# Attention on one core: the order of a pair's last transposes and of the copy of its turned unit 6

## The edit

In pairs 0 to 14 PE computes the scores of unit 3 of the next pair before the transposes of unit 6, and not behind them; the transposes of unit 6, `transpose_last`, `spread_rinv` and the transposes of unit 0 of the next pair then stand in a row. ACT copies the turned unit 6 one step later: behind the exponentials of unit 2 of the next pair, and ahead of those of unit 3. The order of DVE is kept.

```diff
@@ block.tensor, pair() @@
                 for u in range(NU):
-                    if before and u == 1:
+                    if before and u == 1 or more and u == NU - 1:
                         next_scores(u)
                         transposes(p, u)
                     else:
@@ block.scalar, pair() @@
                     if u == 1:
                         copy_pT(p, 2)
-                    if u == NU - 2:
+                    if u == (NU - 1 if more else NU - 2):
                         copy_pT(p, NU - 1)
                     if u == NU - 1 and not more:
                         copy_rinv(p)
```

## The program it belongs to

```python
scores = scale * np.matmul(q, k.transpose(0, 1, 3, 2))
s_pos = np.maximum(s, 0.0)
cum = np.cumsum(s_pos, axis=-1)
bias = -(cum[:, :, :, None] - cum[:, :, None, :])
scores = np.where(causal, -1000000000.0, scores + np.minimum(bias, 0.0))
scores = scores - np.max(scores, axis=-1, keepdims=True)
attn = np.exp(scores)
attn = attn / (np.sum(attn, axis=-1, keepdims=True) + 1e-09)
return np.matmul(attn, v).astype(np.float32)
```

## Baseline

| | before |
|---|---|
| median of 3 runs | 719.72 us |
| profiled execution, its own time | 720.58 us |
| its span in the profile | 718.9 us |
| PE busy | 710.9 us (99%) |
| PEld (weight loads) busy | 650.1 us (90%) |
| DVE busy | 434.7 us (60%) |
| ACT busy | 286.4 us (40%) |
| in the attention, 50 to 214 us: PE / DVE / ACT / POOL busy | 162.0 / 117.1 / 134.4 / 143.4 of 164 us |
| granted TensorE clock in that stretch | 1.00 |

### Its profile

One profiled execution on the slowest core, in us unless ns is written; L12 is line 12 of the kernel. 1 busy time (PEld: TensorE's weight loads), 2 busy tenths in 40 slices (PEclk: granted clock), 3 DMA queues, 4 the chain that ended last, 5 costly groups with the idle time before them and its releaser, 6 DMA issues.

```text
span 718.9 us, 12833 instructions
## 1 busy us (share of the span) xinstructions
PE 710.9 (99%) x4694; PEld 650.1 (90%) x4694; DVE 434.7 (60%) x912; ACT 286.4 (40%) x633; POOL 302.0 (42%) x256
## 2 busy tenths in 40 slices
PE   8999999999999999999999999999999999999998
PEld 7788989999989999999999999999888888888886
DVE  4746677777672532487778067663665656565753
ACT  4438888788783222241114111232223223222231
POOL 4955999999969999930000000039100000000000
PEclk9999999999999999999999999999999999999999
DMA  8599788778724836658872078750000000000001
GB/s 255 181 213 311 173 206 214 179 197 198 197 76 187 267 118 250 225 215 243 255 252 70 1 217 255 230 218 17 1 15 29 15 29 15 29 15 29 15 29 45
DMA packets 39765, 102.18 MB, mean 142 GB/s; under 512 B 6577, under 2 KB 16817, under 8 KB 38705
## 3 DMA queue, kind: packets, MB, share of 16 engines
q1 hardware_dynamic: 39728, 101.71, 47.2%
HBM read 74.74 MB, written 22.23 MB: 135 GB/s over the span
## 4 chain that ended last, share of the span: by engine, by line
PE 94%; DVE 2%; DMA 2%; ACT 1%; issue 0%; SPq 0%; POOL 0%; POOLq 0%
PE ps L916 16%; PE ps L978 14%; PE ps L952 14%; PE ps L814 9%; PE ps L933 9%; PE ps L737 6%; PE ps L769 5%; PE ps L877 5%; PE ps L713 3%; PE ps L664 3%; PE ps L714 3%; PE ps L961 2%; DMA kb<-rel_dram 1%; PE ps L783 1%; PE ps L722 1%; PE ps L721 1%
## 5 line engine op out<-in xcount | busy, mean ns | idle before, releaser
L916 PE MATMUL ps<-xs_hi,ring 128*128 128x384 f32 x448 | 114.1, 334 | 0.0
L638 POOL TENSOR_TENSOR st<-st,mhalf 128x1 f32<-128x1 f32 x18 | 9.9, 551 | 190.0 <-DVE st L1412 190.0
L1036 ACT ACTIVATE prob<-prob,nmax 128x128 f32<-128x128 f32 (+2 forms) x144 | 83.3, 581 | 13.4 <-DVE nmax L1299 12.1
L916 PEld LDWEIGHTS ps<-xs_hi,ring 128*128 128x128 f32 x448 | 81.0, 188 | 0.1
L592 POOL TENSOR_TENSOR wb_raw<-wb_raw,g_sb 128x1024 f32<-128x1024 f32 x4 | 9.3, 2318 | 167.0 <-DMA wb_raw<-w_out 167.0
L916 PE MATMUL ps<-xs_lo,ring 128*128 128x384 f32 x224 | 74.8, 334 | 0.0
L1299 DVE CUSTOM_DVE_ANT_0 prob<-ps,maskd 128x128 f32<-128x128 f32 (+3 forms) x128 | 59.6, 486 | 5.6 <-PE ps L714 4.8
L737 PE MATMUL ps<-ident,prob 128*128 128x128 f32 x384 | 59.3, 276 | 0.6 <-ACT prob L1036 0.6
L978 PE MATMUL ps<-wb_hi,zT_hi 128*128 128x512 f32 x144 | 57.5, 399 | 0.0
L1389 DVE TENSOR_REDUCE hneg<-ps 128x1 f32<-128x1024 f32 x18 | 22.1, 1225 | 58.4 <-PE ps L952 58.4
L933 PE MATMUL ps<-abw_main,wo_hi 128*128 128x384 f32 x224 | 56.8, 334 | 0.0
(11 more groups left out here) (172 smaller groups left out, 1819.4 us busy)
## 6 DMA issues: line engine op xcount, KB each, us to landing
ring<-wx_dram SPq DMA_DIRECT2D x56, 512.0 KB, 4.5
qraw<-qT SPq DMA_DIRECT2D x32, 288.0 KB, 4.5
kraw<-kT SPq DMA_DIRECT2D x32, 288.0 KB, 4.5
wx_dram<-wx_out SPq DMA_DIRECT2D x8, 1024.0 KB, 4.0
wx_dram<-wx_out SPq DMA_DIRECT2D x8, 768.0 KB, 4.0
kb<-kst SPq DMA_DIRECT2D x16, 288.0 KB
out<-osb SPq DMA_DIRECT2D x18, 256.0 KB, 2.0
vv<-v_main SPq DMA_DIRECT2D x16, 256.0 KB, 4.5
```

What stands on the lines that cost most here:

```text
L916: mm = e.matmul(ps[:, bank(c, i), 0:NT], x[:, part, ws], y[:, i, k, :], start=(k == 0 and t == 0), stop=(k == 1 and t == 2))
L1036: ins = e.activation(x, x, ACT.Exp, scale=-1.0, bias=nmax[:, s:s + 1], accum_out=rsum[:, par, s:s + 1])
```

## On the chip

New time over old: 1.0174, so slower.

The kernel after takes 732.25 us (median of 4 runs, 730.64 to 733.19); the kernel before took 718.81 us in the same comparison (4 runs, 717.52 to 721.29). The ratio is 1.0174, with a 95% interval of 1.0151 to 1.0197: slower by 13.4 us, and inside the predicted range of 729 to 738 us.

What follows compares the result with a forecast made beforehand. PE was taken to bound the attention and later stages. About 1.2 us idle a pair, less 0.1 for the saved switch, gave about 1.05; fifteen pairs make 15.5 us, 719.7 + 15.5 = 735.2. Predicted 735 us, range 729 to 738.

Steps and rivals of the forecast that it cites:

- PE sets the pace and nothing behind the wait has slack to give back: Attention: DVE and ACT follow PE, so PE's idle time of about 1.2 us a pair is lost, less 0.1 saved.
- The exponentials of unit 2 can't start sooner: ACT, pair's end: they wait for the row maximum DVE begins at 166.90, so start at 167.59 as before, ACT free at 168.19.
- The copy then ends, and unit 0 follows 0.1 us behind: Pair's end: ACT's copy of unit 6 ends at 168.78; unit 0 is turned from about 168.87 instead of 167.79.
- One switch from transposes to scores fewer saves 0.1 us: PE, each pair: first score matmul behind a switch takes 0.26 us, otherwise about 0.17; 1.5 us in 15 pairs could be saved.
- The sum of 15.5 us: Attention: the forecast's total loss, about 1.05 us a pair over fifteen pairs, added to 719.7 us.

## Looking back

### Why the prediction was right

The attention is worked in pairs of heads, and a pair in units 0 to 6. The main cause of the 13.4 us is one wait of TensorE (PE in the profile), once a pair. The transposes of the next pair's unit 0 write the PSUM bank that unit 6 was turned into, and so wait until ACT has copied unit 6 out. The change put that copy behind the exponentials of unit 2, so it started 2.51 us behind the load of unit 5's transposes (171.38 to 173.89) instead of 1.52 us. TensorE's weight loads stood idle 0.91 us, and that pair took 11.26 us instead of 10.36; on average a pair took 11.30. ACT's new order alone gave 731.81 us against 718.55 before; TensorE's new order alone gave 722.19. With the whole change kept, but unit 0 turned into another bank, free at that time, the kernel took 723.43 us. With ACT's copy of the spread reciprocals moved ahead of the exponentials of unit 3 besides, it took 718.48 us. This takes away the whole loss.

- "PE sets the pace and nothing behind the wait has slack to give back": right. The stretch from the load of unit 0 to that of the next unit 5 is 8.12 us (174.52 to 182.64), and was 8.17 us. The later stages kept their time within 1.8 us: from the last pair's fifth block of unit 6, at 230.4 us before and 240.8 us after, to the end of the span it is 488.5 and 490.3 us. The change is not shown to be the reason, since with ACT's new order alone, which loses as much in the attention, the same stretch takes 488.4 us (241.7 to 730.1).
- "The exponentials of unit 2 can't start sooner": nearly right. They start 1.90 us behind the load of unit 5, and 1.99 us before. The row maximum sets their start now, with 0.28 us of idle ACT ahead of them; before, ACT's copy of unit 6 did, which ran until then. So the term was 0.09 us too large.
- "The copy then ends, and unit 0 follows 0.1 us behind": in the pair shown it is 0.63 us from the start of the copy to unit 0's load, and 0.70 in the next one (185.15 to 185.85), where 0.68 was taken. With the point on the exponentials, the stretch from unit 5 to unit 0 came to 3.14 and 3.21 us, against 3.27 by the forecast. The forecast took the 0.1 us from before, where the loads of unit 0 followed straight on the loads ahead of them (167.35 + 0.47 = 167.82) and did not wait for the copy; that it fits is in part luck.
- "One switch from transposes to scores fewer saves 0.1 us": wrong, though it did not move the sum: a saving ahead of the wait would only have made the wait longer. The first score matmul behind transposes does take 0.26 us to the next one, and 0.18 without a switch (171.80 to 172.06, and 172.06 to 172.24). But the four transposes of unit 6 take 0.36 us where a score matmul follows (166.45 to 166.81, before) and 0.44 us where more transposes follow (172.59 to 173.03, after): what is saved in front of the scores comes back among the transposes. From the load of unit 5 to the first matmul that spreads the reciprocals, past the same work, it is 1.86 us before (165.60 to 167.46) and 1.87 us after (171.38 to 173.25). The 718.48 us of the kernel with the new order and no new wait say the same: the grouping is worth nothing that can be measured, to within 1.3 us.
- The sum of 15.5 us was 2.1 us too large. By its own times the forecast moved unit 0 from 2.19 to 3.27 us behind unit 5, 1.08 us a pair (it wrote 1.05, which 15 times is 15.75). The pairs lost 0.93 on average, 14.0 us.

The two halves of the change do not add: alone they cost 3.6 and 13.3 us, together 13.4. Both act through the same wait, and only the later of their two conditions ends it. TensorE's order makes the copy possible 0.33 us later (its start moves from 1.52 to 1.85 us behind the load of unit 5), while the exponentials hold it until 2.51 us in either case.

Once the other bank took the first wait away, ACT's delay showed at the next thing that it owes TensorE; 724 us was expected of that kernel before it ran, and 723.43 measured. The copy of the reciprocals ended 4.17 us behind unit 5, and the tail's products, before at 3.90 us, loaded at 4.28 us. That was 4.9 us of the kernel's time, which moving that copy forward gave back. The prediction named only the wait for the bank; this second wait lay hidden behind it.

### What to carry to other kernels

When a copy out of PSUM is moved back in its engine's queue, look for who writes that bank next. In this kernel the consumer of the copied data came much later, and the writer of the bank came at once: before, the copy ended at 167.71 and the next writer's loads began at 167.79, so there was next to no slack: with TensorE's new order alone the copy started 0.33 us later and the loads 0.30 us later. Add the durations from the last fixed event (here the row maximum) to that writer, and compare with the time at which the writer's engine gets there. And judge a grouping of like instructions by the time from a fixed start to a fixed end of the whole stretch, not by the first instruction behind a switch.

### What the runs showed of the hardware that was not expected

- Transposes of 128x128 start every 0.11 us in a row (173.03 and 173.14). Behind the start of a set of four, the next matmul starts 0.08 us sooner when it is a score matmul (0.36 against 0.44 us); from there to the second score matmul it then takes 0.08 us more (0.26 against 0.18 us). The Trainium skill, page "TensorE: Matmul & The Clock Gate", section "Part 4: PE-mode transpose", gives about 275 ns for one in a kernel's context, beside a figure for bf16. The trace of after agrees, with a median of 272 ns for fp32, but what a transpose costs in a row is its 0.11 us of spacing.
- ACT starts its next instruction before the profile shows the one before it as ended: behind the copy at 173.89, 0.57 us long, the exponentials of unit 3 began at 174.37. So a queue of ACT takes less time than the sum of its durations: the copy ahead of the exponentials held them up by 0.48 us.
- TensorE's idle time of about 0.9 us in each pair of 11.26 us did not move the granted clock, which was 1.00 over the attention (50 to 226 us) as before.
